# The first MLP's mish as a table function of ScalarE, read twice from PSUM

## What was changed

ScalarE computes mish with its own table function, `ACT.Mish`, directly from the PSUM banks. It reads them twice in each step: once into the rounded high operand, once in full precision into `g_raw`. VectorE only subtracts the one from the other (`g_low`), in the same step instead of the next. The release of the banks (`g_done`) now comes from ScalarE's second read. The high part's write waits, as before, until `down` has read that buffer. The VectorE operations of mish, the exponential and the inverse on ScalarE, and their buffers and semaphores go. The space in memory that they held is left as padding, so that the other tensors keep their places. The loops over the four middle chunks are written out in Python on all three engines.

```diff
@@ -40,7 +40,6 @@
 WIDTH = [P * (t + 1) for t in range(4)] + [S]
 STAT = (0, 2, 4, 6, 8)
 MASKED = -float(2 ** 30)
-EXP_MAX = 485165195.4
 
 
 W_EARLY = 14
@@ -173,11 +172,10 @@
 
         mlp1 = ExitStack()
         gHL = [sb(f"gHL{i}", [P, 2, 2, N], F32R, at=mlp1) for i in range(2)]
-        elementwise = [sb(f"elementwise{i}", [P, 2 * N], at=mlp1) for i in range(5)]
-        sb("apart", [P, 640], at=mlp1)
+        sb("apart", [P, 6 * N + 640], at=mlp1)
+        g_raw = [sb(f"g_raw{i}", [P, 2, N], at=mlp1) for i in range(2)]
         x2sb = sb("x2sb", [P, DT, N], at=mlp1)
         mlp1.close()
-        eb, ab, sharp = elementwise[0:2], elementwise[2:4], elementwise[4]
         sb("mlp_room", [P, 8 * N + 10 * N + 640 + DT * N])
 
 
@@ -244,12 +242,6 @@
         xL_done = sem("xL_done")
         up_done = sem("up_done")
         down_done = sem("down_done")
-        e_done = sem("e_done")
-        d_done = sem("d_done")
-        n_done = sem("n_done")
-        ln_done = sem("ln_done")
-        r_done = sem("r_done")
-        sharpened = sem("sharpened")
         g_done = sem("g_done")
         gH_done = sem("gH_done")
         gL_done = sem("gL_done")
@@ -679,26 +671,14 @@
                     act.wait_ge(b_full, n - 1)
                 act.activation(wHL[n % 2][:, A22:S4 + 1, 0], wop[n % 2][:, 6:8], ACT.Copy).then_inc(w_high2, 1)
 
-            def g_high(s, j):
-                act.wait_ge(g_done, s + 1)
+            def mish(s, j):
+                act.wait_ge(up_done, 2 * s + 2)
 
                 need(act, down_done, 2 * (s - 1))
-                act.activation(gHL[j % 2][:, :, 0], ab[j % 2][:].rearrange("p (f n) -> p f n", f=2), ACT.Copy)\
-                    .then_inc(gH_done, 1)
-
-            def exp_h(s, j):
-                act.wait_ge(up_done, 2 * s + 2)
-
-                need(act, sharpened, 3 * s - 3)
-                act.activation(eb[j % 2][:].rearrange("p (f n) -> p f n", f=2), ps[:, 2 * (j % 2):2 * (j % 2) + 2, 0:N],
-                               ACT.Exp).then_inc(e_done, 1)
-
-            def inverse(s, j):
-
-                act.wait_ge(n_done, s + 1)
-                act.activation(eb[j % 2][:], ab[j % 2][:], ACT.Ln, bias=2.0).then_inc(ln_done, 1)
-                act.wait_ge(ln_done, s + 1)
-                act.activation(eb[j % 2][:], eb[j % 2][:], ACT.Exp, scale=-1.0).then_inc(r_done, 1)
+                act.activation(gHL[j % 2][:, :, 0], ps[:, 2 * (j % 2):2 * (j % 2) + 2, 0:N], ACT.Mish).then_inc(gH_done, 1)
+
+                need(act, gL_done, s - 1)
+                act.activation(g_raw[j % 2][:], ps[:, 2 * (j % 2):2 * (j % 2) + 2, 0:N], ACT.Mish).then_inc(g_done, 1)
 
             def evacuate_x2(c):
                 act.wait_ge(down_done, F1 * c + F1)
@@ -711,14 +691,11 @@
                     s = J1 * c + j
                     if j == 2 and not first:
                         evacuate_x2(c - 1)
-                    exp_h(s, j)
+                    mish(s, j)
                     if last and j == 5:
                         block_high(0)
-                    if j >= 1 or not first:
-                        g_high(s - 1, j - 1)
                     if j == 3 and not last:
                         x_high(c + 1, 1 - par)
-                    inverse(s, j)
                     if last and j in (0, 4):
                         guess_rms(j // 4)
                     if last and j == 5:
@@ -727,12 +704,11 @@
 
 
             chunk1(0, 0, first=True)
-            with act.Fori(0, CHUNKS // 2 - 1) as i:
+            for i in range(CHUNKS // 2 - 1):
                 chunk1(2 * i + 1, 1)
                 chunk1(2 * i + 2, 0)
             chunk1(CHUNKS - 1, 1, last=True)
             LAST = CHUNKS * J1
-            g_high(LAST - 1, J1 - 1)
             block_high(1)
             weight_high1(1)
             weight_high2(1)
@@ -994,39 +970,10 @@
                     probT_out(g, 1, pT2[:, 0], ring(g, PT2A), 0)
                     probT_out(g, 1, pT2[:, 1], ring(g, PT2B), 1)
 
-            def mish_numerator(s, j):
-
-                e, n = eb[j % 2][:], ab[j % 2][:]
-                dve.wait_ge(e_done, s + 1)
-
-                need(dve, gL_done, s - 1)
-                dve.tensor_scalar(n, e, EXP_MAX, 2.0, ALU.min, ALU.add).then_inc(d_done, 1)
-                dve.wait_ge(d_done, s + 1)
-                dve.scalar_tensor_tensor(out=n, in0=e, scalar=EXP_MAX, in1=n, op0=ALU.min, op1=ALU.mult)\
-                    .then_inc(n_done, 1)
-
-            def mish(s, j):
-
-                n, r = ab[j % 2][:], eb[j % 2][:]
-                dve.wait_ge(r_done, s + 1)
-                dve.wait_ge(n_done, s + 1)
-
-                need(dve, sharpened, 3 * s)
-                dve.scalar_tensor_tensor(out=sharp[:], in0=n, scalar=2.0, in1=r, op0=ALU.add, op1=ALU.mult)\
-                    .then_inc(sharpened, 1)
-                dve.wait_ge(sharpened, 3 * s + 1)
-                dve.scalar_tensor_tensor(out=sharp[:], in0=sharp[:], scalar=2.0, in1=r, op0=ALU.subtract, op1=ALU.mult)\
-                    .then_inc(sharpened, 1)
-                dve.wait_ge(sharpened, 3 * s + 2)
-                dve.scalar_tensor_tensor(out=n, in0=sharp[:], scalar=-1.0, in1=n, op0=ALU.mult, op1=ALU.mult)\
-                    .then_inc(sharpened, 1)
-                dve.wait_ge(sharpened, 3 * s + 3)
-                g = n.rearrange("p (f n) -> p f n", f=2)
-                dve.tensor_tensor(g, ps[:, 2 * (j % 2):2 * (j % 2) + 2, 0:N], g, ALU.mult).then_inc(g_done, 1)
-
             def g_low(s, j):
                 dve.wait_ge(gH_done, s + 1)
-                dve.tensor_tensor(gHL[j % 2][:, :, 1], ab[j % 2][:].rearrange("p (f n) -> p f n", f=2),
+                dve.wait_ge(g_done, s + 1)
+                dve.tensor_tensor(gHL[j % 2][:, :, 1], g_raw[j % 2][:],
                                   gHL[j % 2][:, :, 0].bitcast(F32), ALU.subtract).then_inc(gL_done, 1)
 
             def mean_square(c, bank):
@@ -1087,9 +1034,7 @@
             def chunk1(c, par, first=False, last=False):
                 for j in range(J1):
                     s = J1 * c + j
-                    mish_numerator(s, j)
-                    if j >= 1 or not first:
-                        g_low(s - 1, j - 1)
+                    g_low(s, j)
                     if j == 4 and not last:
                         x_low(c + 1, 1 - par)
                     if last:
@@ -1110,16 +1055,14 @@
                             weight_low2(0)
                         if j == 7:
                             block_low(0)
-                    mish(s, j)
 
             dve.wait_ge(gvec_in, 16)
             chunk1(0, 0, first=True)
-            with dve.Fori(0, CHUNKS // 2 - 1) as i:
+            for i in range(CHUNKS // 2 - 1):
                 chunk1(2 * i + 1, 1)
                 chunk1(2 * i + 2, 0)
             chunk1(CHUNKS - 1, 1, last=True)
             LAST = CHUNKS * J1
-            g_low(LAST - 1, J1 - 1)
             block_low(1)
             weight_low1(1)
             weight_low2(1)
@@ -1647,7 +1590,7 @@
                     probT(g, 2, 1, ring(g, PT2B), 0).then_inc(pT_ps, 1)
 
             chunk1(0, 0, first=True)
-            with pe.Fori(0, CHUNKS // 2 - 1) as i:
+            for i in range(CHUNKS // 2 - 1):
                 chunk1(2 * i + 1, 1)
                 chunk1(2 * i + 2, 0)
             chunk1(CHUNKS - 1, 1, last=True)
```

## What the kernel has to compute

```python
def _moe_ref(x, w_in, w_out):            # x: 2304 x 512, w_in: 512 x 2048, w_out: 2048 x 512
    h = x @ w_in
    sp = np.where(h > 20.0, h, np.log1p(np.exp(np.minimum(h, 20.0))))
    g = h * np.tanh(sp)                  # mish(h)
    return (g @ w_out).astype(np.float32)

def reference(**kwargs):
    ...
    attn_out = _attn_ref(**attn_kwargs)
    ...
    x = _moe_ref(x=x, **moe_kwargs)
    return _moe2_ref(x=x, **moe2_kwargs)
```

## Where the time went without the edit

| what | value |
|---|---|
| time, median of 3 runs | 995.21 us (994.45 to 995.66) |
| profiled execution: time, span | 995.41 us, 993.5 us |
| PE busy | 967.1 us, 97% of the span |
| PE weight loads busy | 887.1 us, 89% |
| DVE busy | 777.4 us, 78%, 1092 instructions |
| ACT busy | 505.2 us, 51%, 867 instructions |
| POOL busy | 258.5 us, 26% |
| chain that ended last | PE 78%, DVE 14%, issue 3%, ACT 3%, DMA 1% |
| L1405, `up` on PE, 1152 matmuls | 198.1 us busy, 6.3 us idle before, put down to L1025 (last operation of `mish`) |
| L1424, `down` on PE, 1008 matmuls with w_early | 172.4 us busy, 2.3 us idle before, put down to L1029 (`g_low`) |

### Its profile

One profiled execution on the slowest core, in us unless ns is written; L12 is line 12 of the kernel. 1 busy time (PEld: TensorE's weight loads), 2 busy tenths in 40 slices (PEclk: granted clock), 3 DMA queues, 4 the chain that ended last, 5 costly groups with the idle time before them and its releaser, 6 DMA issues.

```text
span 993.5 us, 17279 instructions
## 1 busy us (share of the span) xinstructions
PE 967.1 (97%) x6536; PEld 887.1 (89%) x6536; DVE 777.4 (78%) x1092; ACT 505.2 (51%) x867; POOL 258.5 (26%) x243
## 2 busy tenths in 40 slices
PE   7999999989999999999999999999999999999997
PEld 5777666679999999999999989998899998999986
DVE  6888888878778788788899997877868778676443
ACT  4555554524453444534444546656566665665432
POOL 4455457310000000000055015562025640156100
PEclk9999999989999999999999999999999999999999
DMA  7666765321001010010101105332153321332122
GB/s 183 154 167 160 196 168 160 94 66 33 1 33 33 33 32 1 32 32 25 50 19 39 36 22 181 100 92 66 42 191 96 108 63 54 104 99 85 32 64 64
DMA packets 136376, 79.71 MB, mean 80 GB/s; under 512 B 64240, under 2 KB 123760, under 8 KB 136304
## 3 DMA queue, kind: packets, MB, share of 16 engines
q1 hardware_dynamic: 134960, 78.18, 27.3%
q10 hardware_dynamic: 1344, 0.56, 0.2%
HBM read 64.49 MB, written 14.22 MB: 79 GB/s over the span
## 4 chain that ended last, share of the span: by engine, by line
PE 78%; DVE 14%; issue 3%; ACT 3%; DMA 1%; POOL 0%; ACTq 0%; DVEq 0%; SPq 0%; POOLq 0%
PE ps L1460 18%; PE ps L1405 14%; PE ps L1424 14%; PE ps L1565 14%; PE ps L1368 4%; PE ps L1375 4%; PE ps L1362 3%; PE ps L1350 2%; DVE elementwise L1018 1%; DVE wHL L1078 1%; DVE elementwise L1015 1%; DVE elementwise L1021 1%; DVE elementwise L1005 1%; PE ps L1382 1%; ACT wHL L668 1%
## 5 line engine op out<-in xcount | busy, mean ns | idle before, releaser
L1405 PE MATMUL ps<-xHL,w_in_slots 128*128 128x384 f32 x1152 | 198.1, 329 | 6.3 <-DVE elementwise L1025 6.3
L1405 PEld LDWEIGHTS ps<-xHL,w_in_slots 128*128 128x128 f32 x1152 | 190.7, 191 | 6.9 <-issue 4.4
L1424 PE MATMUL ps<-gHL,w_early 128*128 128x384 f32 x1008 | 172.4, 328 | 2.3 <-DVE gHL L1029 2.3
L1424 PEld LDWEIGHTS ps<-gHL,w_early 128*128 128x128 f32 x1008 | 166.5, 191 | 2.6 <-DVE gHL L1029 2.6
L1460 PE MATMUL ps<-xt,wHL 128*128 128x384 f32 x816 | 144.2, 326 | 0.0
L1565 PE MATMUL ps<-wo,uHL 128*128 128x512 f32 x648 | 140.8, 379 | 0.0
L1565 PEld LDWEIGHTS ps<-wo,uHL 128*128 128x128 f32 x648 | 122.3, 189 | 17.1
L1460 PEld LDWEIGHTS ps<-xt,wHL 128*128 128x128 f32 x816 | 134.4, 189 | 0.0
L1460 PE MATMUL ps<-xb,wHL 128*128 128x384 f32 x708 | 129.5, 328 | 3.1 <-DVE col L1191 2.8
L1460 PEld LDWEIGHTS ps<-xb,wHL 128*128 128x128 f32 x708 | 116.6, 189 | 6.8 <-DVE col L1191 5.7
L693 ACT ACTIVATE elementwise<-ps 128x768 f32<-128x768 f32 x48 | 38.9, 811 | 150.7 <-PE ps L1405 131.4
(11 more groups left out here) (144 smaller groups left out, 1569.0 us busy)
## 6 DMA issues: line engine op xcount, KB each, us to landing
wop<-in_moe_w_gate SPq DMA_DIRECT2D x36, 256.0 KB, 3.4
wop<-in_moe_w_val SPq DMA_DIRECT2D x36, 256.0 KB, 3.3
wo_raw<-in_moe_w_out SPq DMA_DIRECT2D x36, 256.0 KB, 3.5
xraw<-x_scratch SPq DMA_DIRECT2D x12, 384.0 KB, 4.3
x_scratch<-x2sb SPq DMA_DIRECT2D x6, 768.0 KB, 3.2
xr<-x_scratch SPq DMA_DIRECT2D x6, 768.0 KB, 6.8
out_x<-osb SPq DMA_DIRECT2D x17, 256.0 KB, 3.7
raw_q<-in_q SPq DMA_DIRECT2D x32, 128.0 KB, 3.1
```

What stands on the lines that cost most here:

```text
L1405: mm = pe.matmul(ps[:, f % 4, 0:N], w[:, b, t], alternate(xHL[par][:, a, t]), start=n == 0, stop=n == 11, skip_group_check=True)
L1424: mm = pe.matmul(ps[:, 4 + t, 0:N], slot_of(f)[:, b, t * P:(t + 1) * P], alternate(gHL[f // 2 % 2][:, f % 2, a]), start=f == 0 and n == 0, ...
```

## Expected

TensorE was taken to set the time in the first MLP, so only its waits on the mish chain could give time: 995.2 - 12.8 + 1 gives 983.5 us, 8 in 10 between 980.5 and 988.5.

## On the chip

The kernel now needs 0.74% less time.

The changed kernel takes 987.98 us (median of 6 runs, 986.81 to 989.42) against 995.43 us for the kernel before in the same comparison (994.45 to 997.69). The ratio is 0.9926, 95% interval 0.9913 to 0.9938, so 7.4 us less. The profiled execution took 988.2 us, its span is 986.3 us.

A forecast was written before the change was run, and what follows sets the result against it.

The forecast's parts named there:

- The waits that were to go: First MLP, TensorE: waits of 4.11, 2.15 and 2.27 us and 4.3 us of slow blocks, together 12.8 us.
- Work in the middle is hidden: First MLP's steps: VectorE and ScalarE operations removed are hidden behind TensorE, so taking them away gives nothing.
- The second read and the table loads: ScalarE, first MLP: second bank read 0.81 us, a few table loads of 1.28 us; added work stays hidden.
- The loops were said to cost nothing: Middle chunks: written-out loops cost nothing that a first pass through them did not already cost.
- About a microsecond returns: At a seam: all three waits go, most slow blocks too, and about 1 us may return as a short wait.
- The other side: Mish or table switches over 3.5 us a read, or straight code starving TensorE: about 1000 us; slower 0.04.

The follow-up runs named there:

- the last chunk alone: Kernel before, loops written out, with the table mish only in the last chunk's eight steps: 997.33 us against 995.67 us, ratio 1.0024.
- the kernel with the middle filled and the seams free: Changed kernel with VectorE and ScalarE filling work in middle steps, kept off chunk seams and the last two steps: 987.17 us against 994.18 us, ratio 0.9934.

## Review

### Why the prediction was right in its direction and short in its sum

Forecast were 983.5 us, with 980.5 to 988.5 as the range, and "faster" at 0.92. Measured were 987.98 us: faster, within the range, near its upper end. The waits that were to go were sized well: 12.8 us forecast, 13.4 us (6.8 + 6.6) by the starts of blocks. What comes back was forecast at 1 us and came to 8.0. (The forecast's own terms add to 983.4.)

**The main cause.** The gain is the entry of the first MLP, 6.8 us by the starts of TensorE's blocks. ScalarE, VectorE and TensorE in the kernel before, the first step's mish from its first operation to its last, and the first `down`:

```profile
206.74 0.81 ACT L693 ACTIVATE elementwise<-ps 128x768 f32<-128x768 f32 x1 [8.12 <-PE ps L1405]
...
214.53 0.96 DVE L1025 TENSOR_TENSOR elementwise<-ps,elementwise 128x768 f32<-128x768 f32 x1
...
222.04 4.06 PE L1424 MATMUL ps<-gHL,w_early 128*128 128x384 f32 x24
```

The mish took from 206.74 to 215.49 us, and TensorE, which at that point has just one block of 3.9 us to do before it wants those banks back, waited 4.11 us and then ran a block in 6.57 us instead of 4.06, with a granted clock of 0.50 of full speed from 215 to 219 us. With two ScalarE reads of 0.81 us each the banks are free at 207.7 us and TensorE doesn't wait: its first `down` starts at 214.73 instead of 222.04 us, of which 6.8 us are the entry's. With the table mish in the first four steps alone that block starts at 214.70 us as well; that kernel's time says nothing, since its other steps reload function tables and took it to 1052.34 us. So the entry's share was never timed alone. It rests on these starts and on what the other parts brought: the loops alone a ratio of 1.0002, the last chunk alone 997.33 us against 995.67 (2.9 us of it a table load and slow matmuls that the changed kernel doesn't have there), and work put back into the middle no time.

**Part of the number is luck.** The places that the change touches gave 6.8 + 6.6 - 8.0 = 5.4 us by the starts of blocks. By that alone the time would have been 990.0 us, above the range. The medians differ by 7.4 us (6.2 to 8.7). In the profiled executions the other 1.8 us lie in attention and the second MLP, whose code did not change, and each of which varies by 2 us from one profiled execution to the next. Why the medians also differ by more than 5.4 us stays open.

**Work in the middle is hidden: right.** The prediction said that what disappears from the steps of the middle chunks gives nothing. The kernel after has 258 us less VectorE work and is 7.4 us faster. With six VectorE operations put back into 30 of the 32 middle steps, and two ScalarE copies into most of them, it took 987.17 us, against 987.98 without, and TensorE was busy for 250 of 250 us there. This was not plain from the start: a first filling of all 32 steps took 994.47 us. It put two copies ahead of ScalarE's eviction of each finished chunk, with waits of 0.86 us at four seams, and VectorE's part of it cost one more wait of 0.81 us in the last two middle steps. Hidden work is hidden only where its place in the queue has room. That eviction (1.44 us) and the two reads ahead of it (1.61 us) must fit beside one TensorE block of 3.9 us, which leaves about 0.85 us; the two copies took 1.73.

**The second read and the table loads: right, nearly.** The second read was priced by the exponential, at 0.81 us, and took 0.80. Six table loads of 1.28 us lie in the last chunk; one of them overruns the 0.85 us that the eviction has left and makes TensorE wait 0.38 us. The loops were said to cost nothing: alone they gave a ratio of 1.0002 (0.9986 to 1.0017).

**About a microsecond returns: here the prediction failed.** It said that all three waits go, the one at the entry and two of 2.15 and 2.27 us in and behind the last chunk, and that about 1 us returns as a short wait at a seam. The two old waits went, with 1.7 us of slow matmuls; by starts of blocks that is 6.6 us. But 8.0 us came back by the same count: two waits of 0.89 us for the mean square, 0.38 us for an eviction, and 3.04 us for the low part of the second MLP's operand, with a block of 5.85 us after it. The term for what returns was sized at 1 us. The prediction looked at whether the new work fits into the time, not at what stands behind it. Before, VectorE made in each step the low part of g of the step before, whose mish was already done, and the preparation of the second MLP followed it without a wait. Now the low part belongs to the same step, and it waits for ScalarE's mish, which waits until `down` of two steps before has read the buffer of g. The preparation comes behind it in VectorE's program and waits with it: VectorE stood idle for 4.55 us and only then did the scaling and the splitting (576.60 to 580.40 us) that TensorE was waiting for. With that preparation moved ahead of the low part in the last chunk, and nothing else, the kernel took 981.23 us, 6.8 us less than the changed kernel's 987.98 (6.4 by the two ratios, each against its own runs of the kernel before); and of TensorE's waits in the first MLP only the 0.38 us is left. With that, and 0.65 us returned by the starts of blocks, it is the kernel that the prediction had described.

**The other side.** The way to a slower kernel was to be mish or its table loads several times as long as the exponential, over 3.5 us a read, or written-out loops that starve TensorE. Neither came: a read takes 0.81 us, and the loops alone change nothing that can be measured.

### What to carry to other kernels

When an engine loses work, look for the places where the bottleneck waits for it, and price those alone: here 6.8 us of one pause and the slow block behind it carried the gain, while 258 us of VectorE time carried nothing. Then go through each in-order queue once more with the new order: an instruction moved to an earlier step brings its wait with it, and everything behind it waits too, even on an engine that is now half idle. What need not wait for it should stand ahead of it.

### What the runs showed of the hardware that was not expected

**Table loads depend on what was used before.** The kernel before computes exponentials and logarithms in all 48 steps with a single load at its start, at 2.62 us. With mish in the first four steps, the same logarithm and exponential load a table each time, 1.28 us: 88 loads in 44 steps, and 1052.34 instead of 995.22 us. It is not mish alone: in its second MLP, behind silu, the kernel before does the same, timeline of ScalarE:

```profile
677.31 1.28 ACT L635 ACT_TABLE_LOAD   x1
678.61 0.84 ACT L635 ACTIVATE both_rms<-both_ms 128x768 f32<-128x768 f32 x1
679.47 1.28 ACT L637 ACT_TABLE_LOAD   x1
```

In the changed kernel the root mean square in the last chunk shows it too, timeline of ScalarE:

```profile
516.82 1.28 ACT L621 ACT_TABLE_LOAD   x1
518.37 0.52 ACT L621 ACTIVATE rms<-ms 128x384 f32<-128x384 f32 x1 [0.26 <-DVE ms L982]
518.91 1.28 ACT L623 ACT_TABLE_LOAD   x1
520.20 0.52 ACT L623 ACTIVATE rms<-rms 128x384 f32<-128x384 f32 x1
```

The Trainium skill, page "ScalarE: Activation LUTs", section "Table sets: the hidden batching unit", says that a logarithm followed by an exponential takes one load, since one set holds both. The 48 steps of the kernel before agree with it; the rows behind mish and silu don't, with a load for each of the two. Which tables these loads fetch, and why, no run here shows. The same page, section "What ACT_TABLE_LOAD costs", gives about 1283 ns for a load and about 1380 ns more for a drain; the load agrees, 1283 ns here, while no drain is to be seen: the load at 518.91 starts 0.02 us after the activation before it ends, and its activation starts at 520.20.

**Equal pauses, unequal clocks.** TensorE paused 3.04 us in the changed kernel and the next block took 5.85 us; the granted clock was 0.50 of full speed from 582 to 584 us, which is the level of 1.2 GHz. It paused 3.02 us at the same place in the kernel with the middle filled and the seams free, the block took 4.17 us, and the granted clock was 1.00 from 581 to 586 us. Timeline of TensorE in that kernel:

```profile
581.36 4.17 PE L1434 MATMUL ps<-xb,wHL 128*128 128x384 f32 x24 [3.02 <-DVE xb L1043]
```

In the kernel before, a pause of 2.15 us was followed by a block of 4.17 us and one of 2.27 us by one of 5.77 us. So a slow block of some 1.7 us more comes behind some pauses of 2 to 3 us and not behind others, and the length of the pause alone does not tell which. The Trainium skill, page "TensorE: Matmul & The Clock Gate", section "Part 1: The HAM clock gate", says that the number of slow matmuls at a kernel's start varies between runs of one kernel. The traces here are one execution of each kernel, so no run shows whether these blocks vary in that way.
